# Tensor-engine transposes whose results nobody reads, and an earlier start for the second layer's operands

**Profiler page.** How to read it: one execution, slowest core, us unless ns; L and a number is a source line. 1 busy time by engine, 2 the same in 40 slices (tenths; PEclk the granted TensorE clock), 3 DMA queues, 4 the chain that set the end, 5 groups by cost and what they waited for, 6 DMA issues and landing times.

```text
span 1694.6 us, 26909 instructions
## 1 busy us (share of the span) xinstructions
PE 1665.6 (98%) x9379; PEld 1358.5 (80%) x9379; DVE 1163.5 (69%) x1688; ACT 860.8 (51%) x1435; POOL 865.6 (51%) x770
## 2 busy tenths in 40 slices
PE   7999999999999999999999999999999999999999
PEld 5777788888888888887778888888888888888787
DVE  5766676876778766867796678767875787565611
ACT  5774665566656666544454545444444444434311
POOL 4676545465555455476755773545445544533200
PEclk9999999999999999999999999999999999999999
DMA  8999876699978988698868986765576556655772
GB/s 295 363 319 354 299 256 231 213 371 321 317 237 306 358 305 282 233 380 302 275 230 303 314 281 208 269 218 193 188 265 216 192 186 239 211 192 191 252 230 79
DMA packets 281126, 443.76 MB, mean 262 GB/s; under 512 B 15136, under 2 KB 171808, under 8 KB 279840
## 3 DMA queue, kind: packets, MB, share of 16 engines
q1 hardware_dynamic: 280992, 442.04, 76.4%
HBM read 352.32 MB, written 89.65 MB: 261 GB/s over the span
## 4 chain that ended last, share of the span: by engine, by line
PE 49%; DVE 2%; issue 0%; ACT 0%; DVEq 0%
PE up_b L687 12%; PE up_e L687 8%; PE up_a L687 8%; PE dn_b L718 6%; PE dn_e L718 4%; PE dn_a L718 4%; PE up_e L728 2%; PE up_a L728 2%; PE dn_a L750 0%; PE dn_b L750 0%; PE dn_e L750 0%; PE att L750 0%; DVE acc L957 0%; DVE xraw L972 0%; DVE h_sum L925 0%
## 5 line engine op out<-in xcount | busy, mean ns | idle before, releaser
L687 PE MATMUL up_b<-x_hi,wu 128*128 128x512 f32 x1152 | 402.1, 390 | 0.0
L687 PE MATMUL up_e<-x_hi,wu 128*128 128x512 f32 x768 | 274.9, 399 | 0.0
L687 PE MATMUL up_a<-x_hi,wu 128*128 128x512 f32 x768 | 267.7, 389 | 0.0
L957 DVE TENSOR_TENSOR acc<-dn_b,acc 128x512 f32<-128x512 f32 x256 | 176.0, 688 | 121.4 <-PE dn_b L718 120.8
L687 PEld LDWEIGHTS up_b<-x_hi,wu 128*128 128x128 f32 x1152 | 216.5, 188 | 45.8 <-DVE h_odd L908 0.5
L718 PE MATMUL dn_b<-h_hi,wd 128*128 128x512 f32 x576 | 224.6, 390 | 0.5 <-DVE acc L957 0.4
L687 PE MATMUL up_b<-x_lo,wu 128*128 128x512 f32 x576 | 224.2, 389 | 0.0
L1195 ACT ACTIVATE gate<-up_b 128x512 f32<-128x512 f32 x96 | 57.4, 598 | 312.6 <-PE up_b L687 312.6
L957 DVE TENSOR_TENSOR acc<-dn_e,acc 128x512 f32<-128x512 f32 x176 | 120.9, 687 | 128.8 <-PE dn_e L718 128.3
L687 PEld LDWEIGHTS up_e<-x_hi,wu 128*128 128x128 f32 x768 | 144.6, 188 | 32.1
L687 PEld LDWEIGHTS up_a<-x_hi,wu 128*128 128x128 f32 x768 | 144.2, 188 | 30.1
(11 more groups left out here) (242 smaller groups left out, 3532.9 us busy)
## 6 DMA issues: line engine op xcount, KB each, us to landing
wu<-wu_kept SPq DMA_DIRECT2D x96, 1024.0 KB, 5.7
wu<-wu_kept SPq DMA_DIRECT2D x96, 768.0 KB, 7.2
wd<-wd_kept SPq DMA_DIRECT2D x96, 512.0 KB, 4.8
wd<-wd_kept SPq DMA_DIRECT2D x108, 384.0 KB, 6.6
wu_kept<-prep SPq DMA_DIRECT2D x96, 256.0 KB, 4.9
wd_kept<-prep SPq DMA_DIRECT2D x48, 256.0 KB, 3.8
prep_raw<-wu_in SPq DMA_DIRECT2D x48, 256.0 KB, 7.0
wu_kept<-ow SPq DMA_DIRECT2D x12, 768.0 KB, 5.1
```

What stands on the lines that cost most here:

```text
L687: mm = pe.matmul(up_ps[BANK_OF[i]][:, :], wu[:, slot, c, wp, W_AT[i], :], (x_hi, x_lo)[xp][:, i, c, :], start=OPENS[i] and c == 0 and z == ...
L957: dve.tensor_tensor(to, dn_ps[of][:, :], to, ALU.add).then_inc(acc_done, 1)
```

**Old kernel.**

| | us |
|---|---|
| median of 3 runs | 1691.22 |
| lowest to highest | 1689.44 to 1696.3 |
| the profiled execution's own time | 1696.34 |
| its span | 1694.6 |
| TensorE busy (PE) | 1665.6 (98%) |
| VectorE busy (DVE) | 1163.5 (69%) |
| ScalarE busy (ACT) | 860.8 (51%) |
| GpSimd busy (POOL) | 865.6 (51%) |
| DMA, mean over the span | 262 GB/s |

**Computes.**

```python
# q, k, v: (8, 8, 576, 64), cut into chunks of 64 tokens
scores = scale * np.matmul(q_c, k_c.transpose(0, 1, 2, 4, 3))
attn = softmax(scores)                  # over the 64 tokens of a chunk
x = matmul(attn, v_c)                   # -> x: (4608, 512)
# layer 1
g = x @ w_gate; x = silu(g) * (x @ w_val) @ w_out          # d_ff 1536
# layer 2
xn = x / sqrt(mean(x * x) + 1e-06) * rms_g
g = xn @ w_gate2; out = silu(g) * (xn @ w_val2) @ w_out2
```

**Change tried.** Five things. (1) `keep_busy` puts transposes of the unit matrix, whose results nobody reads, into the tensor engine's stream: ten ahead of the first scores, a few between the first four units' pieces, and twenty between the first units and the odd tile's first block. (2) Eight pieces of layer 2 are made in the first pair, two in each period of two blocks; the periods in the fourth pair go from five to three, those of the fifth pair stay three at other blocks. (3) The low parts of the last 24 pieces all go to VectorE. (4) In the odd tile's last blocks GpSimd forms the sums of the weight block after next before it splits a piece. (5) In the last steps VectorE splits "S1" before it gathers.

```diff
-PREP = [p for f in range(FC) for p in up_sums(0, f)] + down_sums(0, *range(FC))
+SECOND_LAYER = [(1, kind_, f_, c_, sums_) for f_ in range(FC) for kind_, c_ in (("u", 0), ("u", 1), ("d", 0)) for sums_ in (False, True)]
+PREP = [p for f in range(FC) for p in up_sums(0, f)] + down_sums(0, 0, 1, 2, 3)
+for m_ in range(1, 5):
+    PREP += down_sums(0, 2 * m_ + 2, 2 * m_ + 3) + SECOND_LAYER[2 * m_ - 2:2 * m_]
+PREP += SECOND_LAYER[8:]
...
-PREP_PERIODS = [FC * q + f for q, fs in ((1, range(0, 10, 2)), (2, range(0, 10, 2)), (3, range(0, 10, 2)), (4, (2, 4, 6))) for f in fs]
+PREP_PERIODS = [FC * q + f for q, fs in ((1, range(0, 10, 2)), (2, range(0, 10, 2)), (3, (0, 2, 6)), (4, (0, 2, 6))) for f in fs]
+FROM_PERIODS = len(PREP) - 4 * len(PREP_PERIODS)
+FROM_NORM = len(PREP) - 4 * 6
...
         if k in ODD_LOADS:
-            n, e = 0, k - ODD_LOADS[0]
-            at = (None, 3, 5, 6, 7)
-        elif k < 36:
-            m, e = divmod(k - ODD_LOADS[1] - 1, 2)
-            n, at = 2 * m, (2, 7, 8, 9, 11)
+            e = k - ODD_LOADS[0]
+            n, at = 0, (None, 3 + e, 5 + e, 6 + e, 7 + e)
+        elif k < ODD_LOADS[1] + 3:
+            e = k - ODD_LOADS[1] - 1
+            n, at = 0, (2 + e, 5, 7 + e, 8 + e, 10 + e)
+        elif k < FROM_PERIODS:
+            m, nth = divmod(k - ODD_LOADS[1] - 3, 4)
+            n, at = 2 * m + 2, ((1, 5, 7, 8, 10), (2, 7, 8, 9, 11), (2, None, 8, 9, 11), (2, 8, 9, 10, 12))[nth]
...
+PREP_LO_ON_DVE = [k % 2 == 0 or k >= FROM_NORM for k in range(len(PREP))]
...
+            def keep_busy(to, times):
+
+                for _ in range(times):
+                    pe.transpose(to, ident[:, :], ident[:, :])
+
+            keep_busy(up_ps[0][:, 256:384], 10)
             for u, r in FIRST_PE:
                 (scores, transposes, weighted)[r](u)
-
+                if r == 0 and u < 2:
+                    keep_busy(up_ps[0][:, 256:384], 4 - 2 * u)
+                if (u, r) == (3, 0):
+                    pe.wait_ge(centered, 1)
+                    keep_busy(att_ps[0][:, 256:384], 3)
+                if (u, r) == (0, 1):
+                    pe.wait_ge(centered, 2)
+                    keep_busy(up_ps[1][:, 256:384], 5)
+
+            pe.wait_ge(odd_x_lo, 1)
+            keep_busy(att_ps[0][:, 0:P], 20)
             pe.wait_ge(odd_x_lo, UNITS)
...
                 for at, (d, j) in enumerate(left[:7]):
+                    if f == 0 and at == 0:
+                        split_h_lo(g, "S1")
                     if j:
                         gather(d, j)
                     if f == 0 and at == 1:
-                        split_h_lo(g, "S1")
                         split_h_lo(g, "S2")
...
-                if f + 1 < FC:
+                if f + 1 < FC and f < 8:
                     split_prep_lo(2 * f + 3)
                 if f + 2 < FC:
                     sum_odd_up(f + 2)
+                if f + 1 < FC and f >= 8:
+                    split_prep_lo(2 * f + 3)
```

More of the change, by code:

```diff
@@ L69 @@
 down_sums = lambda layer, *steps: [(layer, "d", s, 0, True) for s in steps]
-PREP = [p for f in range(FC) for p in up_sums(0, f)] + down_sums(0, *range(FC))
+SECOND_LAYER = [(1, kind_, f_, c_, sums_) for f_ in range(FC) for kind_, c_ in (("u", 0), ("u", 1), ("d", 0)) for sums_ in (False, True)]
[3 more added lines that the diff above has]
+PREP += SECOND_LAYER[8:]
 FROM_ODD, ODD_LOADS = 2 * FC, (24, 25)
-for f_ in range(FC):
-    for kind_, c_ in (("u", 0), ("u", 1), ("d", 0)):
-        PREP += [(1, kind_, f_, c_, False), (1, kind_, f_, c_, True)]
 PREP_RING = 4
-PREP_PERIODS = [FC * q + f for q, fs in ((1, range(0, 10, 2)), (2, range(0, 10, 2)), (3, range(0, 10, 2)), (4, (2, 4, 6))) for f in fs]
+PREP_PERIODS = [FC * q + f for q, fs in ((1, range(0, 10, 2)), (2, range(0, 10, 2)), (3, (0, 2, 6)), (4, (0, 2, 6))) for f in fs]
+FROM_PERIODS = len(PREP) - 4 * len(PREP_PERIODS)
+FROM_NORM = len(PREP) - 4 * 6
 def prep_steps():
@@ L85, in prep_steps @@
         if k in ODD_LOADS:
-            n, e = 0, k - ODD_LOADS[0]
-            at = (None, 3, 5, 6, 7)
-        elif k < 36:
-            m, e = divmod(k - ODD_LOADS[1] - 1, 2)
-            n, at = 2 * m, (2, 7, 8, 9, 11)
-        else:
[L92 to L95, removed]
+            e = k - ODD_LOADS[0]
[6 more added lines that the diff above has]
+            n, at = 2 * m + 2, ((1, 5, 7, 8, 10), (2, 7, 8, 9, 11), (2, None, 8, 9, 11), (2, 8, 9, 10, 12))[nth]
+        else:
+            m, nth = divmod(k - FROM_PERIODS, 4)
+            n, at = PREP_PERIODS[m], ((1, None, 6, 8, 10), (1, 5, 7, 9, 11), (2, None, 8, 9, 11), (2, 8, 9, 10, 12))[nth]
+        steps[k] = [None if a is None else 7 * n + a for a in at]
     return steps
@@ L100 @@
 PREP_LOAD, PREP_SUM, PREP_HI, PREP_LO, PREP_STORE = range(5)
+PREP_LO_ON_DVE = [k % 2 == 0 or k >= FROM_NORM for k in range(len(PREP))]
+PREP_LO_COUNT = [sum(on == PREP_LO_ON_DVE[k] for on in PREP_LO_ON_DVE[:k + 1]) for k in range(len(PREP))]
 PREP_STORED = [32 * (k // PREP_RING + 1) for k in range(len(PREP))]
@@ L461, in store_prep @@
                 b = k % PREP_RING
-                sp.wait_ge(prep_lo_pool if k % 2 else prep_lo_dve, k // 2 + 1)
+                sp.wait_ge(prep_lo_dve if PREP_LO_ON_DVE[k] else prep_lo_pool, PREP_LO_COUNT[k])
                 to = wu_kept[layer, f, :, c, :, :] if kind == "u" else wd_kept[layer, f, :, :, :]
@@ L1043, in _ @@
                     for k in preps(n, i, PREP_LO):
-                        if k % 2 == 0:
+                        if PREP_LO_ON_DVE[k]:
                             split_prep_lo(k)
@@ L1493, in _ @@
                     for k in preps(n, i, PREP_LO):
-                        if k % 2:
+                        if not PREP_LO_ON_DVE[k]:
                             split_prep_lo(k)
```

**After the run.** The edit hardly moved the run time (-0.35%).

| | before | after |
|---|---|---|
| median | 1692.6 us (8 runs) | 1687.43 us (8 runs) |
| lowest to highest | 1689.44 to 1696.3 | 1685.59 to 1688.74 |
| ratio | | 0.9965 (95% interval 0.9957 to 0.9974) |
| profiled execution's own time, span | 1696.34, 1694.6 | 1686.93, 1685.1 |

The change makes the kernel 0.35% faster, about 5 us. The two profiled executions lie 9.4 us apart, because that of before was the slowest of its eight runs. So a difference between these two traces is not yet an effect of the change; the experiments show which ones are.

What follows compares the result with a forecast made beforehand. The prediction took the tensor engine to set the end, with only its few waits and half-clock stretches to be won. Its terms, 1 + 3 + 1 - 1 = 4 us (0.25%), gave 1687 us, range 1680 to 1693.

Steps and rivals of the forecast that it cites:

- The start, 1 us won by the transposes: Up to the odd tile's first block: clock regained by added transposes, less their cost, wins about 1 us net.
- if the added transposes hold the clock up, that comes back: At the start: 3.4 us of full-speed work, lost to a granted clock of 0.66 from 20 to 30 us, returns.
- Their price, 0.22 us each: Before the odd tile's first block: twenty transposes take about 4.4 us, so the block begins some 2 us later.
- GpSimd's order, 3 to 3.5 us: End of odd tile: the new order removes a 2.01 us idle stretch and half of a 3.5 us clock loss.
- The clock behind the first pair's wait: First pair: the 3.2 us idle stretch for a unit's probabilities stays or moves; only half the 3.5 us clock loss goes.
- Later, 1 us: Fourth and fifth pairs and tail, 5.1 us of low-part waits: fewer periods and earlier S1 split win perhaps 1 us.
- take some back: Fourth and fifth pairs and tail: twelve more low parts on VectorE reduce the later win, by an amount not given.
- The first pair, 1 us lost: First pair: moved pieces use helpers' idle time but add transfers where DMA share was 1.00; costs 1 us.
- the 11 us of the other side: First pair: late weights in four periods, 2 us each, plus clock drops, give 1698 us; slower by over 0.5%: chance 0.05.

**Why the forecast of 1687 us came out, and why its reasons were mostly wrong.**

The main cause of the measured gain is the new schedule of layer 2's pieces (eight of them made in the first pair, three periods in place of five in the fourth) together with making the low parts of the last 24 pieces on VectorE. Without the added transposes the kernel still took 1688.8 us, 0.9976 (0.9967 to 0.9985) of the kernel before, out of 0.9965 (0.9957 to 0.9974) for the whole change. With the new schedule but the old division of the low parts it took 1691.08 us without the transposes and 1691.22 us with them, 0.9992 and 0.9990. All three have GpSimd's new order too, which alone gave 0.9996 (0.9987 to 1.0005), and the earlier split of S1. The transposes, which give the change its name, won nothing that was measured: alone 1693.55 us against 1693.2, ratio 1.0000 (0.9992 to 1.0009).

Where the kernels part can be read off the traces, between the points at which ScalarE first works on a given block. Times in us; five traces have the old schedule of pieces, four the new one:

| stretch | old schedule | new schedule |
|---|---|---|
| start to the first pair | 143.4 to 148.5, mean 146.1 | 142.0 to 145.1, mean 143.7 |
| first three blocks of the first pair | 42.6 to 42.7 | 42.8, 41.5, 39.7, 40.0 |
| from there to the fourth pair | 520.9 | 521.5 to 522.4 |
| fourth pair | 176.9 to 179.5, mean 178.1 | 174.7 to 176.0, mean 175.1 |
| fifth pair | 173.3 to 173.8 | 173.6, 174.0, 174.3, 174.8 |
| the rest | 630.4 to 630.5 | 630.4 to 630.5 |

In the second and the fifth row the new schedule's four stand in this order: the full change, the same without transposes, then the two with the old division of the low parts, without and with the transposes. This division touches nothing ahead of the fourth pair, so what parts the four in the second row is the draw of each run (the transposes are long over). The table shows where time is won, and less well how much: it is one execution of each kernel, and for the last two kernels that was the fastest and the second fastest of eleven.

The forecast's sum was 1 us at the start, 3 from GpSimd's order, 1 later, less 1 in the first pair: 4 us, with about 5 measured. The total was right by errors that cancelled. And the number 1687 fell out because the 4 us were taken off the median of three runs, 1691.22 us; off that of eight, 1692.6 us, they give 1688.6.

- *The start, 1 us won by the transposes.* Wrong, and the failed step is "if the added transposes hold the clock up, that comes back". The window of 20 to 30 us had a granted clock of 0.66 in the one profiled run of before, which was its slowest of eight. Three of the six kernels traced without transposes kept a clock of 1.00 through it, on the same code of the tensor engine. With the transposes the clock could still fall at another place: 15.7 us in the kernel that had them alone. More than that, the tensor engine does not set the pace there: in all ten traces, with and without transposes, the odd tile's first matmul began 0.46 to 0.64 us after VectorE began its last low part. A win of 1 us is too small for the times alone to exclude; it is the traces that show none.
- *Their price, 0.22 us each.* Too high: twenty took 2.40 us, 0.12 each. The row it was taken from (four transposes in 1.11 us) ran at half speed, though the clock column said 1.00; the same four took 0.66 us after the change. The Trainium skill, page "TensorE: Matmul & The Clock Gate", Part 1, says that the default state is the throttled one and that activity releases it. The trace agrees: with ten transposes ahead of them, the second unit's score matmuls took 218 ns each, against 311 ns before, at the same printed clock. It was so in two of the three kernels with these ten; in the third they still took about 311 ns.
- *GpSimd's order, 3 to 3.5 us.* Wrong. Done alone it gave 1692.41 us against 1693.2, 0.9996 (0.9987 to 1.0005). The idle stretch that it was to remove was 2.0 us before, and 1.9 us with the new order, alone or in the full change. The cause was read rightly: the weight block's low part on GpSimd ended 0.1 us before the block's first matmul in every trace. What failed is the remedy. The sums came 1.1 us earlier, but the prep piece's split that they had overtaken, 1.29 us, was put between them and this low part.
- *The clock behind the first pair's wait.* The forecast let it stay, "or move". Here lies a gain that it did not count: the clock fell to half for 3.4 us behind the 3.2 us wait for a unit's probabilities in all six traces with the old first pair, and in one of the four with the new one. Over all runs of a kernel the mean granted clock was 0.9978 before (74 runs) and 0.9989 after (8 runs), and 0.9983 to 0.9988 in the other three with the new schedule, against 0.9972 to 0.9985 in the other five with the old first pair; 0.0011 of 1690 us makes an estimate of 1.9 us of the 5.
- *Later, 1 us.* Sized too small. The fourth pair is 3.1 us shorter by the means of the table, the largest difference in it. Idle time of the tensor engine from 740 to 900 us was 4.4 us before and 1.7 us after. Five traces with the thinner fourth pair (1.4 to 2.4 us) and five with the old one (2.8 to 4.4 us) do not overlap; thinning alone gave 1.4 us there.
- *Twelve more low parts on VectorE "take some back".* The wrong sign in the full change. With only the odd low parts put back on GpSimd it took 1691.22 us, 0.9990 (0.9980 to 1.0001), against 0.9965. On the old schedule the same move gave 1.0010 (1.0001 to 1.0019), so the fear was right for that schedule and wrong for the new one.
- *The first pair, 1 us lost.* Right from its fourth block on: up to the fourth pair the new schedule took 0.6 to 1.5 us more. Ahead of that the full change's trace shows a trade: a wait of 3.2 us became one of 1.3 us, and a new one of 1.8 us came; on the same code up to there, in the two kernels with the old division, the new wait was 0.4 us, and the first three blocks took 2.6 and 2.9 us less than before. The feared lateness of weights, the 11 us of the other side, did not come. The room there is worth more than it costs: when the two periods taken from the fourth pair went to the ends of the second and third pair instead, the kernel took 1696.94 us, 1.0026 (1.0017 to 1.0035), with 4.3 us of new idle time.

What stays open: how the division of low parts wins. The times show it: with the transposes the intervals lie apart (0.9965 with the low parts on VectorE, 0.9990 with the old division), without them they overlap a little (0.9976 and 0.9992). But in one trace of each with the transposes the tensor engine's idle time from 740 to 900 us is the same, 1.7 us. The fifth pair took 173.6 and 174.0 us with the new division and 174.8 and 174.3 us with the old one, which is 0.3 to 1.2 us of the 4 us by the medians. The profiled run with the old division was one of the faster of its own, which spread from 1688 to 1698 us; the change's own eight runs spread over only 3 us. That it saves the slow draws is a guess. The earlier split of S1 in the last steps was not tried alone.

**What to carry to other kernels.**

Work that only keeps the tensor engine busy pays where that engine's speed sets the pace; find first who releases the instruction after the gap, and here it was VectorE. A half-clock stretch in one profiled run can be a draw of that run: look at where that run stands among its own times, and at a second trace of the same code, before it is priced. An instruction that is moved out of the way of one thing stands in the way of the next: here a split of 1.29 us was moved from ahead of the sums to ahead of the low part that the tensor engine waited for. Moving preparation between stages pays by the room at the destination: the same eight pieces gave 0.9990 and 0.9992 when made in the first pair, and 1.0026 at the ends of the second and third.

**What the runs showed of the hardware.**

The printed granted clock starts as 1.00 and can be trusted only from its first recorded change on, at 18.4 us before: until then the units' score matmuls took 311 ns. That first change lies at 17.2 to 20.7 us in the seven kernels without the ten early transposes, and at 4.8, 5.5 and 10.6 us in the three with them, where matmuls of the same shape took 218 ns from then on. Half-clock stretches inside the runs lasted 3.4 us, once 6.8 us, and their places differed between kernels whose code up to there is the same.

One VectorE subtraction (the first weight's low part, two SBUF inputs) took 1.69 us in some kernels and 0.69 us in others with the same code, beside a GpSimd one of the same kind. The kernel before, VectorE and GpSimd:

```profile
19.54 1.69 DVE L859 TENSOR_TENSOR ow<-ow_raw,ow 128x512 fp32r<-128x512 f32 x1
...
19.41 1.27 POOL L1367 TENSOR_TENSOR ow<-ow_raw,ow 128x512 fp32r<-128x512 f32 x1
```

The kernel with GpSimd's order alone changed:

```profile
19.31 0.69 DVE L859 TENSOR_TENSOR ow<-ow_raw,ow 128x512 fp32r<-128x512 f32 x1
...
19.35 1.79 POOL L1367 TENSOR_TENSOR ow<-ow_raw,ow 128x512 fp32r<-128x512 f32 x1
```

Whoever starts first is quick, and the other is longer by 0.5 us (GpSimd) or 1.0 us (VectorE). The Trainium skill, page "SBUF — State Buffer", section "SBUF: two separate sides", says that such operations take a shared port pair as an exclusive lock for the whole instruction. The traces agree: whichever came second ended about as late as if it had waited for the other (VectorE's 0.55 us after GpSimd's, GpSimd's 1.14 us after VectorE's). Here the draw moves the odd tile's start by about a microsecond: 22.61 and 22.69 us without transposes, 22.51 and 23.33 us with them, where VectorE came second; 21.38 us without and 21.70 us with them where it came first. In all ten traces it is 22.5 to 23.3 us in the six where VectorE came second and 21.4 to 21.8 us in the four where it came first. This accounts for the 0.9 us by which the block began earlier after the change. VectorE came first in two of the six kernels without transposes and in two of the four with them; that they have no part in the draw is not shown.
